# A three-stage attention and expert kernel: shorter first attention steps, another order of the step, and a gate of exponentials

**Profiler page.** One profiled execution on the slowest core, in us unless ns is written; L12 is line 12 of the kernel. 1 busy time (PEld: TensorE's weight loads), 2 busy tenths in 40 slices (PEclk: granted clock), 3 DMA queues, 4 the chain that ended last, 5 costly groups with the idle time before them and its releaser, 6 DMA issues.

```text
span 650.0 us, 10112 instructions
## 1 busy us (share of the span) xinstructions
PE 632.6 (97%) x3799; PEld 538.7 (83%) x3799; DVE 218.5 (34%) x408; ACT 166.2 (26%) x338; POOL 191.6 (29%) x182
## 2 busy tenths in 40 slices
PE   6899989999999999999999999999999999999997
PEld 3677768888788888888999898898989898998987
DVE  7345654333622242225132231313222231222222
ACT  7356642322321232223111111111111111111111
POOL 1468837818800000004830018500078000000000
PEclk9579999999999999999999999999999999999999
DMA  8546511302300000001310003200022000001011
GB/s 254 170 131 175 144 51 48 94 26 59 101 19 1 0 1 0 0 0 34 94 52 1 0 0 92 87 0 0 0 59 86 0 0 0 0 0 40 0 40 40
DMA packets 19816, 30.85 MB, mean 47 GB/s; under 512 B 3440, under 2 KB 12656, under 8 KB 19792
## 3 DMA queue, kind: packets, MB, share of 16 engines
q1 hardware_dynamic: 19664, 30.50, 15.9%
q10 hardware_dynamic: 128, 0.03, 0.0%
HBM read 28.43 MB, written 1.97 MB: 47 GB/s over the span
## 4 chain that ended last, share of the span: by engine, by line
PE 93%; DVE 4%; issue 1%; DMA 0%; ACT 0%; SPq 0%; DVEq 0%
PE bank L537 48%; PE bank L622 9%; PE bank L621 9%; PE bank L620 9%; PE bank L579 4%; PE bank L573 4%; PE bank L576 3%; PE bank L403 2%; PE bank L432 2%; PE bank L442 2%; DVE qd L835 1%; DVE mem L843 1%; DVE pr L828 1%; PE bank L513 1%; PE bank L506 0%
## 5 line engine op out<-in xcount | busy, mean ns | idle before, releaser
L537 PE MATMUL bank<-xx,wab 128*128 (+1 forms) x960 | 234.3, 395 | 1.3 <-DVE xx L852 1.3
L537 PEld LDWEIGHTS bank<-xx,wab 128*128 128x128 f32 x960 | 178.8, 188 | 42.5 <-DVE xx L852 1.6
L947 DVE SCALAR_TENSOR_TENSOR act_l<-bank,act_h 128x512 fp32r<-128x512 f32 x96 | 66.3, 691 | 237.2 <-ACT act_h L744 237.1
L744 ACT ACTIVATE act_h<-bank 128x512 fp32r<-128x512 f32 x96 | 57.4, 598 | 282.9 <-PE bank L622 216.5
L297 POOL TENSOR_TENSOR wab<-raw,zeros 128x768 fp32r<-128x768 f32 (+2 forms) x32 | 40.3, 1260 | 187.9 <-PE bank L579 120.9
L537 PE MATMUL bank<-xx,ex 128*128 x384 | 92.7, 391 | 0.0
L537 PEld LDWEIGHTS bank<-xx,ex 128*128 128x128 f32 x384 | 70.9, 188 | 13.4
L907 DVE TENSOR_TENSOR prod<-prod,bank 128x512 f32<-128x512 f32 x36 | 24.7, 686 | 105.0 <-PE bank L537 105.0
L621 PE MATMUL bank<-wab,act_h 128*128 128x320 f32 x192 | 59.4, 309 | 0.0
L622 PE MATMUL bank<-ex,act_l 128*128 128x320 f32 x192 | 59.3, 309 | 0.0
L622 PE MATMUL bank<-wab,act_l 128*128 128x320 f32 x192 | 59.3, 309 | 0.0
(11 more groups left out here) (113 smaller groups left out, 650.4 us busy)
## 6 DMA issues: line engine op xcount, KB each, us to landing
raw<-w SPq DMA_DIRECT2D x16, 320.0 KB, 3.0
raw<-w SPq DMA_DIRECT2D x16, 256.0 KB, 2.6
nat_s<-nat SPq DMA_DIRECT2D x12, 324.0 KB, 4.3
qk_s<-qk SPq DMA_DIRECT2D x24, 160.0 KB
raw<-w SPq DMA_DIRECT2D x16, 128.0 KB, 2.7
tok<-o_gate SPq DMA_DIRECT2D x3, 640.0 KB, 4.8
raw<-w_out SPq DMA_DIRECT2D x6, 320.0 KB, 3.0
raw<-w_a SPq DMA_DIRECT2D x4, 384.0 KB, 3.6
```

What stands on the lines that cost most here:

```text
L537: last = nc.tensor.matmul(psum, a, b, start=start and i == 0, stop=stop and i == len(passes) - 1)
L744: nc.scalar.activation(act_h[:, f % 2, :], bank[f % 4][:, :], ACT.Relu).then_inc(hh_ready, 1)
L947: nc.vector.scalar_tensor_tensor(act_l[:, f % 2, :], bank[f % 4][:, :], 0.0, act_h[:, f % 2, :].bitcast(F32), ALU.max, ALU.subtract).then_ ...
```

**Old kernel.**

- measured, median of 3 runs: 651.13 us (644.97 to 653.23)
- the profiled execution: its span: 650.0 us
- TensorE busy: 632.6 us (97%)
- share of TensorE in the chain that ended last: 93%
- TensorE waits for `qd` before the carried outputs (L432), first 110 us: 4.8 us over 10 waits
- TensorE busy, 40 to 60 us: 18.75 of 20 us
- GpSimd busy, 40 to 60 us: 17.85 of 20 us
- one step in the chain (63.18 to 69.00 us): own outputs 1.00, scores 1.12, `pr` twice 1.17, `mem` 0.75, `qd` 0.61, carried outputs 1.07 us
- VectorE, mean of one: `pr` 684 ns, `qd` 682 ns, `quo` 128x320 491 ns, `den` 160 and 162 ns, `x_lo` 128x384 556 ns

**Computes.**

```python
# B, H, S, D = 2, 8, 768, 40; all float32
for t in range(S):
    m_new = np.maximum(f_gate[:, :, t] + m, i_gate[:, :, t])
    f_stab = np.exp(f_gate[:, :, t] + m - m_new)
    i_stab = np.exp(i_gate[:, :, t] - m_new)
    m = m_new
    C = f_stab * C + i_stab * outer(v[t], k[t])      # D x D for each head
    n = f_stab * n + i_stab * k[t]
    denom = np.maximum(np.abs(n . q[t]), 1.0)
    y[:, :, t] = (1 / (1 + np.exp(-o_gate[:, :, t]))) * (C @ q[t]) / denom
x = y as (1536 tokens, 320)
x = ((x @ w_a) * (x @ w_b)) @ w_out                  # 320 -> 1536 -> 320
p = probs / (probs.sum(-1) + 1e-9)
out = sum over e of p[:, e] * (relu(x @ w1[e]) @ w2[e])   # 4 experts, 320 -> 1024 -> 320
```

**Change tried.** It works steps 0 and 1 without a carried part (no memory, no decayed queries, no query exponents). The sums of chunk 0 are used in fp32 directly, in place of three bf16 parts; those of chunk 1 are made beside step 0; those of chunks 2 to 5 move mostly to GpSimd. The gate is exp(-o) for one step at a time inside the loop, and the normalisation becomes `num / (den * (1 + exp(-o)))` on VectorE, with a reciprocal of 320 columns in place of 8. GpSimd keeps only a copy of the gated outputs' last columns and gets the decay of the memory. TensorE's step has the update before the scores, VectorE's step the memory before `pr`. The first four turns are issued in steps 7 to 10, and the first half of the first up product stands ahead of the carried outputs of step 11. The loads are put in another order.

```diff
+FIRST_MEMORY = 2
+FIRST_TURN = 7
 # sync: queries and values of step 0 come ahead of the output gates
-            for t in range(NBLK):
-                tiles = slice(t * TPB, (t + 1) * TPB)
-                sp.dma_start(tok_x[:, tiles, 0:DM], o_gate[:, tiles, :]).then_inc(gate_in[t], 16)
...
+            load_queries(0)
+            load_values(0)
...
+            load_output_gates(0)
 # gpsimd
-                nc.gpsimd.tensor_tensor(tok[:, at + DM:at + XW], quo[:, b, 2 * P:DM], tok[:, at + 2 * P:at + DM], ALU.mult).then_inc(rest_gated, 1)
-                pool.wait_ge(rest_gated, n + 1)
-                nc.gpsimd.tensor_tensor(tok[:, at:at + DM], quo[:, b, :], tok[:, at:at + DM], ALU.mult).then_inc(x_ready, 1)
+            def decay_memory(n):
+
+                b = n % 2
+                pool.wait_ge(last_ready, n + 1 - FIRST_MEMORY)
+                pool.wait_ge(mem_ready, n - 1)
+                nc.gpsimd.tensor_tensor(mem_left[:, b], mem[:, b], eg_last[:, b].to_broadcast([P, PAIRS, V1]), ALU.mult).then_inc(mem_left_ready, 1)
+
+            def repeat_rest(n):
+
+                at = ((n % 2) * NC + n // 2) * XW
+                pool.wait_ge(x_ready, n + 1)
+                nc.gpsimd.tensor_copy(tok[:, at + DM:at + XW], tok[:, at + 2 * P:at + DM]).then_inc(rest_twice, 1)
...
+            for n in range(1, STEPS - 2):
+                if n >= FIRST_MEMORY:
+                    decay_memory(n)
+                if n + 1 < STEPS - 2:
+                    weigh_values(n + 1)
+                repeat_rest(n - 1)
+                mlp_piece(n - 1)
 # tensor
+                    if c == 0:
+                        pick, row = cst[0:2 * H, 2 * P + h:2 * P + h + 1].to_broadcast([2 * H, P]), e_c[:, :]
+                    else:
+                        pick, row = one_b[0:80, h:h + 1].to_broadcast([80, P]), cum3[0:80, c, 0, :]
...
             def step(n):
                 more = n + 1 < STEPS
                 if more:
                     exponents(n + 1, 0)
+                    if 0 <= n - FIRST_TURN < TPB:
+                        turn_x(n - FIRST_TURN)
                     exponents(n + 1, 1)
-                carried_outputs(n)
-                if not more:
-                    turn_x(1)
+                    if n == EARLY:
+                        turn_late_terms()
+                else:
+                    pe.wait_ge(pieces_split, 6)
+                    pe.wait_ge(xl_ready, TPB)
+                    pe.wait_ge(decay_ready, 2 * STEPS - 1)
+                    up_half(0, 0, 0)
+                if n >= FIRST_MEMORY:
+                    carried_outputs(n)
                 own_outputs(n)
+                if n < STEPS - 2:
+                    update(n)
                 if more:
                     scores(n + 1)
-                    query_exponents(n + 1)
-                if n < STEPS - 2:
-                    update(n)
...
+                    if n + 1 >= FIRST_MEMORY:
+                        query_exponents(n + 1)
                 if more:
                     turn_outputs(n)
...
+            pe.wait_ge(fill_ready, 1)
+            warm_up(8)
+            pe.wait_ge(const_ready, 2)
+            exponents(0, 0)
+            exponents(0, 1)
+            for c in range(EARLY):
+                pe.wait_ge(early_u, c + 1)
+                nc.tensor.transpose(ps_n[:, c * 2 * H:(c + 1) * 2 * H], e_u[:, c * P:(c + 1) * P], ident[0:2 * H, 0:2 * H]).then_inc(early_u_turned, 1)
+                if c == 0:
+                    scores(0)
+                    warm_up(3)
 # scalar, once for each step
+                o = tok_x[:, i, 0:DM]
+                nc.scalar.activation(o, o, ACT.Exp, scale=-1.0).then_inc(ogate_ready, 1)
 # vector: the memory
-                for p in range(PAIRS):
-                    last = nc.vector.scalar_tensor_tensor(mem[:, b, p, :], mem[:, b, p, :], eg_last[:, b, p, :], ps_u[:, p * V1:(p + 1) * V1],
-                                                          ALU.mult, ALU.add)
-                last.then_inc(mem_ready, 1)
+                if n < FIRST_MEMORY:
+                    nc.vector.tensor_copy(mem[:, b], new).then_inc(mem_ready, 1)
+                else:
+                    dve.wait_ge(mem_left_ready, n + 1 - FIRST_MEMORY)
+                    nc.vector.tensor_tensor(mem[:, b], mem_left[:, b], new, ALU.add).then_inc(mem_ready, 1)
 # vector: normalise, after the maximum of den
-                nc.vector.reciprocal(den[:, b, :], den[:, b, :]).then_inc(den_ready, 1)
...
-                nc.vector.tensor_tensor(quo[:, b, :].rearrange("p (h d) -> p h d", h=H), num[:, :, 0:D],
-                                        den[:, b, :].rearrange("p (h a) -> p h a", a=1).to_broadcast([P, H, D]), ALU.mult).then_inc(quo_ready, 1)
+                nc.vector.scalar_tensor_tensor(full, y, 1.0, den[:, b, :].rearrange("p (h a) -> p h a", a=1).to_broadcast([P, H, D]),
+                                               ALU.add, ALU.mult).then_inc(den_ready, 1)
+                dve.wait_ge(den_ready, 4 * n + 3)
+                nc.vector.reciprocal(quo[:, b, :], quo[:, b, :]).then_inc(den_ready, 1)
+                dve.wait_ge(den_ready, 4 * n + 4)
+                nc.vector.tensor_tensor(y, num[:, :, 0:D], full, ALU.mult).then_inc(x_ready, 1)
 # vector: the step
             def step(n):
                 more = n + 1 < STEPS
+                if 0 <= n - FIRST_TURN < TPB:
+                    x_lo(n - FIRST_TURN)
+                if n < STEPS - 2:
+                    update_memory(n)
                 if more:
                     probabilities(n + 1, 0)
                     probabilities(n + 1, 1)
-                if n < STEPS - 2:
-                    update_memory(n)
-                if more:
-                    decayed_queries(n + 1)
+                    if n + 1 >= FIRST_MEMORY:
+                        decayed_queries(n + 1)
...
+                normalise(n)
```

More of the change, by code:

```diff
@@ L131, in x_bank, with step_of @@
         def x_bank(i):
-            return ps_q if i < TPB and i % 2 == 1 else ps_u
+            return ps_q if i < TPB else ps_u
+        def step_of(i):
+            return 2 * (i % NC) + i // NC
         def key_term(c, h):
@@ L287, in _ @@
         def _(pool):
[L288 to L291, removed]
+            nc.gpsimd.memset(zeros[:, :], 0.0).then_inc(zeros_ready, 1)
+            for slot in range(4):
+                nc.gpsimd.memset(qk_s[:, slot, 0, :, :], 0.0).then_inc(gaps_clear, 1)
+            pool.wait_ge(zeros_ready, 1)
             def split(src, hi, lo, number):
@@ new lines, in _, with then_late, late_gates @@
+            late_steps = [0]
+            def then_late(op):
+                late_steps[0] += 1
+                op.then_inc(late_step, 1)
+                pool.wait_ge(late_step, late_steps[0])
+            def late_gates():
+                pool.wait_ge(late_gates_in, 32)
+                pool.wait_ge(late_m_in, 32)
+                then_late(nc.gpsimd.tensor_tensor(l_f[:, :], l_f[:, :], l_before[:, :], ALU.add))
+                nc.gpsimd.tensor_tensor(l_f[:, :], l_f[:, :], l_m[:, :], ALU.subtract).then_inc(late_decays, 1)
+                then_late(nc.gpsimd.tensor_tensor(l_i[:, :], l_i[:, :], l_m[:, :], ALU.subtract))
@@ new lines, in late_sums @@
+            def late_sums():
+                l_c, l_b = l_cum[:, 0, :], l_cum[:, 1, :]
+                pool.wait_ge(late_c, 1)
+                pool.wait_ge(late_decays, 1)
+                nc.gpsimd.tensor_tensor(l_i[:, :], l_i[:, :], l_c, ALU.subtract).then_inc(late_u, 1)
+                then_late(nc.gpsimd.tensor_tensor(l_b, l_c, l_f[:, 0:1].to_broadcast([LATE, P]), ALU.add))
+                then_late(nc.gpsimd.tensor_copy(l_parts[:, 0], l_cum[:, :, :]))
+                then_late(nc.gpsimd.tensor_tensor(l_left[:, :, :], l_cum[:, :, :], l_parts[:, 0], ALU.subtract))
+                then_late(nc.gpsimd.tensor_copy(l_parts[:, 1], l_left[:, :, :]))
+                nc.gpsimd.tensor_tensor(l_parts[:, 2], l_left[:, :, :], l_parts[:, 1], ALU.subtract).then_inc(late_parts, 1)
@@ L357, in _ @@
+            weigh_values(0)
+            late_gates()
+            weigh_values(1)
+            late_sums()
+            for n in range(1, STEPS - 2):
+                if n >= FIRST_MEMORY:
+                    decay_memory(n)
                 if n + 1 < STEPS - 2:
                     weigh_values(n + 1)
[L359 to L364, removed]
+                repeat_rest(n - 1)
+                mlp_piece(n - 1)
@@ L365, in _ @@
+            repeat_rest(STEPS - 3)
+            mlp_piece(STEPS - 3)
+            repeat_rest(STEPS - 2)
+            mlp_piece(STEPS - 2)
+            repeat_rest(STEPS - 1)
+            for i in range(STEPS - 1, NMLP):
                 mlp_piece(i)
@@ L442, in own_outputs @@
                     last = nc.tensor.matmul(ps_ot[ODD * g:ODD * g + V1, p * P:(p + 1) * P], v_one(s, h), pr[:, b, g, p, :],
-                                            start=False, stop=True, skip_group_check=True)
```

(95 more changed lines are left out.)

252 lines of the change are left out of this document (119 added, 133 removed).

**Forecast.** TensorE was taken to bound from the first MLP product on, VectorE the steady attention steps; 13 - 2 + 3.5 = 14.5 us off 651.1 gave 636.5 us, 8 times in 10 between 626 and 647.

**Outcome.** The kernel now needs 0.76% more time.

The kernel after took 656.42 us (median of 13 runs) against 651.86 us before in the same series: ratio 1.0076, 95% interval 1.0053 to 1.0100, slower by 4.6 us. The profiled execution has a span of 654.1 us.

What follows compares the result with a forecast made beforehand.

Steps and rivals of the forecast that it cites:

- The start: Before carried step 3: its start moves from 44.63 to about 31.5 us, 13 us less.
- own outputs of step 0 at about 11 us: Start of attention: with chunk 1's parts, late sums and first decayed queries off the way, own outputs come at about 11 us.
- the forecast 22: Carried step 2: starts near 22 us in place of 38.69, after steps 0 and 1 of 4 to 7 us each.
- The reciprocal: VectorE's normalisation: grows to 320 columns, at 6.25 ns a column estimated at 2.15 us.
- the gain of the new order: Each steady step: loses the 0.5 us wait for decayed queries and 0.75 us of memory; the reciprocal eats the saving.
- 5.7 forecast: Each steady step: VectorE's operations sum to about 5.7 us, making it the bound at the old 5.8 us period.
- The steady steps: Attention's steady steps: the saving is eaten by the wide reciprocal, and the turns add 2 us.
- 2 us for the turns: Steady steps: four turns add 0.5 us of VectorE each, 2 us more.
- the 0.5 us of the first wide operation: VectorE's steady step: a 0.5 us term ahead of the 2.15 us reciprocal in the 5.7 us sum.
- The end of the attention: Last carried outputs to first up product, 4.68 us before: 4.0 us of product fill the wait, about 3.5 us less.
- The change touches nothing behind: From the first MLP product on: TensorE bounds and nothing changes; only the first 95 us can move.
- The clock: TensorE's low level expected again for about one step, in carried step 2, taking nearly 10 us in place of 5.8.

Runs made afterwards that it cites:

- both edits: Kernel after, with the probabilities' normalisation inside MLP block 0 and the reciprocal back on 8 columns with a tanh gate: 643.37 us, ratio 0.9855.

**Why the prediction was wrong.**

The forecast was 14.5 us faster; the kernel was 4.6 us slower (656.42 against 651.86 us, ratio 1.0076, interval 1.0053 to 1.0100). Two things made it slower. In the attention, the 6.9 us gained at the start were given back by step 10. VectorE's step grew from 5.82 to 6.67 us, through a reciprocal of 320 columns (2.15 us) and an operation that waits for GpSimd, and one step ran at the low clock. And a further 5.6 us went at the seam of the first two MLP blocks, where four small VectorE operations had been put. Each is shown by taking it out: with the reciprocal narrowed back to 8 columns the kernel took 645.23 us, with the four operations put inside block 0 651.5 us, with both 643.37 us.

By the profiles the forecast missed by 18.6 us, in four places: 6.1 us at the start, 5.2 in the steady steps, 0.7 at the end of the attention and 6.6 in the MLP.

- **The start: 13 us forecast, 6.9 measured** (step 3's carried outputs at 37.69 us in place of 44.63). The failed step is "own outputs of step 0 at about 11 us": they began at 18.00. The forecast counted what leaves VectorE's way and did not price what stands on TensorE's. The picks of chunk 0, the matmuls that bring the gate sums into the exponents, are fp32 in the kernel after. They took 1.15 + 1.08 us in step 0 and 2.00 + 2.00 in step 1, ahead of the own outputs of step 0 in TensorE's order, and three filling matmuls took 1.40 us. At the same half clock the four bf16 picks of a later chunk take 0.43 us, so fp32 costs 4.7 times as much here. With bf16 parts for chunk 0 and both edits the own outputs of step 0 began at 14.75 us and the kernel took 639.41 us, 4.0 us less by the medians (2.9 by the ratios). What is left to 11 us includes other work of TensorE at the low clock, such as the scores of step 0 (2.01 us). The carried outputs of step 2 then came at 30.4 us in place of the forecast 22; that only 6.1 us were missed is partly luck, for step 2 took 7.2 us and not nearly 10.
- **The reciprocal: 2.15 us forecast, 2.15 measured.** 6.25 ns a column, from two instructions of 8 and 12 columns, gave 2.15 us; 2153 ns was measured. Put into the kernel before with its normalisation, and so with the wait for GpSimd too, the wide reciprocal made it 11.0 us slower (663.48 us, ratio 1.020). That it cancels the gain of the new order was right too: the one step without a turn and without a wait for GpSimd took 5.54 us, against 5.7 forecast and 5.82 before.
- **The steady steps: no change but 2 us for the turns forecast, 7.2 us lost** between steps 3 and 10. The mis-sized term is the 0.5 us of the first wide operation, (1 + exp(-o)) * den: its mean was 1102 ns, and in three steady steps running 1.62 us. It reads both operands from SBUF, and in those steps it ended 0.35 us after GpSimd's 1.81 us weight instruction did. With that GpSimd instruction in halves its mean fell from 1102 to 722 ns, the step from 6.67 to 5.86 us, and the kernel took 649.33 us, 7.1 less, of which about 2 us were a fall of the clock in step 3 that did not come. The two `pr` operations, which have one input in PSUM, kept their 0.68 us while GpSimd's next weight instruction ran beside them. The Trainium skill, "GPSIMD Engine Reference", section "Specifications", says that GpSimd's SBUF interfaces are shared with VectorE, with contention where a VectorE instruction has two SBUF inputs; the trace agrees, and shows the form: here VectorE waits for the instruction under way. A second part the forecast did not have: step 3 ran at the low clock and took 8.1 us, 2.3 more than before. The turns cost about what was forecast, 0.55 us of VectorE each, but in their steps the first wide operation met less of GpSimd (0.59 to 0.71 us), so three of them took 6.4 us.
- **The end of the attention: 3.5 us forecast, 2.8 measured.** The early half product did fill the wait; the last normalisation, with its wide reciprocal, stood ahead of VectorE's first product and TensorE waited 0.8 us.
- **"The change touches nothing behind" the first product: wrong, by 6.6 us.** The change moved the normalisation of the expert probabilities from ahead of MLP block 0 to the seam of blocks 0 and 1, and the forecast had nothing for it. Ahead of block 0 it had taken 1.4 us (0.19 + 0.28 + 0.23 + 0.70); at the seam, beside a busy GpSimd, 2.8 (0.20 + 1.19 + 0.23 + 1.13), and the first product of block 1 waited for it. TensorE idled 2.86 us, the granted clock fell to 0.51, and the next column tile took 8.36 us for 5.60. Moved inside block 0, where VectorE has slack, the same work made TensorE wait for nothing, and the kernel took 651.5 us, 4.9 less. The move alone in the kernel before cost 2 us by the medians (653.33 us, ratio 1.0033, interval from 0.9999): there the stall of 2.9 us came without a fall of the clock in the profile.
- **The clock.** The forecast had the low level during step 2. It lay elsewhere: in steps 0 and 1 (0.50 from 10 to 20 us and 0.68 from 20 to 30; the own outputs of step 0 took 1.87 us in place of 1.0), not in the carried outputs of step 2 (1.07 us), and again in step 3 (1.86 us). What makes it fall behind one stall of 2.9 us and not behind another stays open. So does why the two edits' gains (4.9 and 11.2 us) came together to only 13.1, beyond the 1.4 us that the narrow reciprocal alone already had at the seam, and about 1 us of the 6.6 in the MLP.

The short first steps and the new order were good: with the losses taken out (probabilities inside block 0, narrow reciprocal with tanh, bf16 parts for chunk 0, turns behind the carried outputs, no filling matmuls behind the first scores, weight pieces one step later) the kernel took 635.17 us, ratio 0.9752 to before (0.9703 to 0.9800). The last three of these were clear of noise in no run that tried one of them alone, or were not tried alone, so what each is worth is not shown.

**What to carry to other kernels.**

Sum each engine's step with every operation at its new shape and with what runs beside it on the engine that shares its memory ports. Here a VectorE operation with both inputs in SBUF waited for the GpSimd instruction under way (1.62 us for 0.49), and cutting that instruction in halves was a cheap cure (0.82 us). Read a diff to its end for small work that has moved: at a seam where the next stage's first product waits, four operations on 12 and 48 columns cost 2 to 5 us, and inside a stage with slack nothing that shows. A precision that saves a few VectorE splits can put more on TensorE's chain; here it did so at the start, where the clock was at its lower level.

**What was unexpected of the hardware.**

- A TENSOR_SCALAR on 128x12, all in SBUF with one tensor input, took 1185 ns beside GpSimd at the seam and 173 to 281 ns elsewhere: the wait is not kept to instructions with two tensors. It ended 0.03 us behind a GpSimd instruction (169.40 to 171.29 us). The Trainium skill names the other case too in the same section of "GPSIMD Engine Reference" (instructions in a 2-port mode); which mode this one ran in no trace here shows.
- A granted clock of 1.00 in a view can mean that nothing was recorded. In the kernel with both edits and without the filling matmuls the profile gives 1.00 from 10 to 20 us, yet eight fp32 pick records took 2.00 us there, as in the kernel after at 0.50, and four bf16 picks took 0.43 us at 25 us, twice the 0.22 to 0.24 us of later steps. The first clock record in that trace begins only at 27.9 us, so the durations were trusted here.
